# First batch: softmax ahead of the sums of values, and the weights' high part ahead of the low, in a pooled-attention and two-layer kernel

### What does this kernel compute?

```python
k_p = k.reshape(B, H, Sp, 8, D).mean(axis=3)
v_p = v.reshape(B, H, Sp, 8, D).mean(axis=3)
scores = (q @ k_p.T) / sqrt(D)
attn = softmax(scores)                      # max subtracted, sum + 1e-9
x = (attn @ v_p) -> (B*S, H*D)
h = x @ w_in;  x = elu(h) @ w_out           # first block
h = x @ w2_in                               # second block
out = ((a0 + a1 h + a2 h^2 + a3 h^3) / (1 + |b0||h| + |b1| h^2 + 1e-6)) @ w2_out
```

### What was edited?

In the prologue VectorE sums the five pieces of keys, copies the transposed queries out of PSUM (ScalarE did that), takes softmax of all three tiles of queries, and then sums the six pieces of values. TensorE transposes the first two tiles of queries ahead of the keys, into banks that the keys don't use. GpSimd expands the keys in two parts and scales the probabilities ahead of the expansion of the values' remainder. ScalarE's and VectorE's later steps are put in a matching order. In the first unit, and in the two up-projections ahead of it, the twelve matmuls of a slice are reordered: eight with the weights' high part first, each with its own wait for `xa_lo` in slice 0, then a wait for `w_lo`, then four with the low part.

```diff
--- before.py
+++ after.py
@@ -185,6 +185,8 @@
         if pro(b):
             return ((bank_a, bank_b), (acc[0], acc[1]), (acc[2], acc[3]))[i] + (i,)
         return bank_a, bank_b, 0
+
+    q0_bank = (hid[1], acc[0], acc[2])
 
     def pv_bank(b, m):
         return hid[m] if pro(b) else hid[2 + m % 2]
@@ -463,9 +465,7 @@
             def q_transpose0(i):
 
                 pe.wait_ge(q0_in[i], 16)
-                if i == 0:
-                    pe.wait_ge(k2_done, 1)
-                a = att_set(-1, i)[0]
+                a = q0_bank[i]
                 for c in range(KT):
                     last = nc.tensor.transpose(a[:, c * AT:(c + 1) * AT], q_raw0[0:AT, i, c * P:(c + 1) * P],
                                                ident[0:AT, 0:AT])
@@ -515,18 +515,34 @@
 
             def up_a(b, half, f, first_w=False):
 
+                if not (isinstance(b, int) and 2 * b + half == 0 and f < 2):
+                    pe.wait_ge(ga_done, step_no(b, half, f) - 1)
                 if first_w:
-                    pe.wait_ge(w_lo_done, f + 1)
+                    up_a_first(f)
+                    return
                 if f == 0:
                     pe.wait_ge(xa_lo_done, b * 8 + 4 * (half + 1))
-                if not (isinstance(b, int) and 2 * b + half == 0 and f < 2):
-                    pe.wait_ge(ga_done, step_no(b, half, f) - 1)
                 n = 0
                 for c in range(KT):
                     for w, x in ((w_hi, xa_hi), (w_lo, xa_hi), (w_hi, xa_lo)):
                         last = mm(hid[f % 2][:, 0:UN], w[:, f, c * P:(c + 1) * P],
                                   x[half][:, c, :], start=(n == 0), stop=(n == 3 * KT - 1))
                         n += 1
+                last.then_inc(ha_psum, 1)
+
+            def up_a_first(f):
+
+                pe.wait_ge(w_hi_done, f + 1)
+                for c in range(KT):
+                    if f == 0:
+                        pe.wait_ge(xa_lo_done, c + 1)
+                    for x in (xa_hi, xa_lo):
+                        mm(hid[f % 2][:, 0:UN], w_hi[:, f, c * P:(c + 1) * P], x[0][:, c, :],
+                           start=(c == 0 and x is xa_hi), stop=False)
+                pe.wait_ge(w_lo_done, f + 1)
+                for c in range(KT):
+                    last = mm(hid[f % 2][:, 0:UN], w_lo[:, f, c * P:(c + 1) * P], xa_hi[0][:, c, :],
+                              start=False, stop=(c == KT - 1))
                 last.then_inc(ha_psum, 1)
 
             def down_a(b, half, f):
@@ -616,9 +632,10 @@
 
             pe.wait_ge(masks_step, 6)
             keep_busy(BUSY_START)
+            q_transpose0(0)
+            q_transpose0(1)
             keys_transpose(-1)
-            for i in range(NAT):
-                q_transpose0(i)
+            q_transpose0(2)
             for i in range(NAT):
                 scores(-1, 1, i)
             keep_busy(BUSY_SOFTMAX)
@@ -670,11 +687,6 @@
                     rows = slice(e * SMAIN, (e + 1) * SMAIN)
                     nc.scalar.mul(vb_hi[rows, :, e, :], v_sum[rows, 0:KT, :], 1.0 / POOL)
                 nc.scalar.copy(vr_hi[0:AT], v_sum[0:AT, KT:NPT, :]).then_inc(v_hi_done, 1)
-
-            def q_out0(i):
-                act.wait_ge(qt_psum, i + 1)
-                nc.scalar.copy(q_ts[i][:].rearrange("p c t -> p (c t)"),
-                               att_set(-1, i)[0][:, 0:KT * AT]).then_inc(qt_done, 1)
 
             def att_exponent(b, half, i):
                 act.wait_ge(shifted, att_no(b, half, i) + 1)
@@ -804,14 +816,13 @@
             nc.scalar.preload_act_table_set("natural_log_exp_and_others")
             keys_out(-1)
             for i in range(NAT):
-                q_out0(i)
+                att_exponent(-1, 1, i)
+            split_w_hi(0)
+            prob_hi(-1, 1, 0)
+            prob_hi(-1, 1, 1)
             values_hi(-1)
-            for i in range(NAT):
-                att_exponent(-1, 1, i)
-                split_w_hi(i)
-            for i in range(NAT):
-                prob_hi(-1, 1, i)
-            for c in range(NAT, PRE_W - 1):
+            prob_hi(-1, 1, 2)
+            for c in range(1, PRE_W - 1):
                 split_w_hi(c)
             for m in range(KT):
                 x_hi(-1, 1, m)
@@ -904,6 +915,11 @@
                 nc.vector.scalar_tensor_tensor(out=vr[0:AT], in0=vr_hi[0:AT].bitcast(F32), scalar=v_neg[0:AT],
                                                in1=v_sum[0:AT, KT:NPT, :], op0=ALU.mult, op1=ALU.add
                                                ).then_inc(v_lo_done, 1)
+
+            def q_out0(i):
+                dve.wait_ge(qt_psum, i + 1)
+                nc.vector.tensor_copy(q_ts[i][:].rearrange("p c t -> p (c t)"),
+                                      q0_bank[i][:, 0:KT * AT]).then_inc(qt_done, 1)
 
             def q_transpose(b, half, i):
 
@@ -1096,18 +1112,23 @@
             dve.wait_ge(r_mask_step, 1)
             nc.vector.tensor_scalar(r_mask[0:AT], r_mask[0:AT], 1.0 / POOL, None, ALU.mult
                                     ).then_inc(r_mask_step, 1)
-            for j in range(NPIECE):
+            for j in range(NC):
                 pool_piece(-1, j)
-            values_lo(-1)
+            for i in range(NAT):
+                q_out0(i)
             shift_scores(-1, 1, 0)
             shift_scores(-1, 1, 1)
             normalise(-1, 1, 0)
             shift_scores(-1, 1, 2)
             normalise(-1, 1, 1)
             normalise(-1, 1, 2)
+            for j in range(NC, NPIECE):
+                pool_piece(-1, j)
+            prob_lo(-1, 1, 0)
+            values_lo(-1)
             split_w_lo(0)
-            for i in range(NAT):
-                prob_lo(-1, 1, i)
+            prob_lo(-1, 1, 1)
+            prob_lo(-1, 1, 2)
             split_w_lo(1)
             for m in range(KT):
                 x_lo(-1, 1, m)
@@ -1145,10 +1166,12 @@
         def _(pool):
             def keys_expand(b):
 
-                pool.wait_ge(kv_summed, b * NPIECE + (NPIECE + NC))
-                ks = k_sum[:].rearrange("p c (o d) -> p c o d", o=1).to_broadcast([P, NC, 2, D])
-                mk = k_mask[:].rearrange("p c (a o) -> p c a o", o=1).to_broadcast([P, NC, 2, D])
-                nc.gpsimd.tensor_tensor(k_exp[:], ks, mk, ALU.mult).then_inc(k_exp_done, 1)
+                for c0, c1 in ((0, 3), (3, NC)) if pro(b) else ((0, NC),):
+                    pool.wait_ge(kv_summed, b * NPIECE + (NPIECE + c1))
+                    ks = k_sum[:, c0:c1].rearrange("p c (o d) -> p c o d", o=1).to_broadcast([P, c1 - c0, 2, D])
+                    mk = k_mask[:, c0:c1].rearrange("p c (a o) -> p c a o", o=1).to_broadcast([P, c1 - c0, 2, D])
+                    last = nc.gpsimd.tensor_tensor(k_exp[:, c0:c1], ks, mk, ALU.mult)
+                last.then_inc(k_exp_done, 1)
 
             def values_expand(b, g):
 
@@ -1241,10 +1264,10 @@
             pool.wait_ge(masks_step, 8)
             keys_expand(-1)
             pool.wait_ge(r_mask_step, 2)
+            for i in range(NAT):
+                scale_probs(-1, 1, i)
             for g in range(NR):
                 values_expand(-1, g)
-            for i in range(NAT):
-                scale_probs(-1, 1, i)
             for t in range(LAG):
                 ga_split_lo(t, t)
             unit(0, 0)
```

### What does the profiler show before the change?

How to read it: one execution, slowest core, us unless ns; L and a number is a source line. 1 busy time by engine, 2 the same in 40 slices (tenths; PEclk the granted TensorE clock), 3 DMA queues, 4 the chain that set the end, 5 groups by cost and what they waited for, 6 DMA issues and landing times. The chain is left out here.

```text
span 1780.3 us, 30248 instructions
## 1 busy us (share of the span) xinstructions
PE 1735.5 (97%) x10400; PEld 1570.4 (88%) x10400; DVE 1254.1 (70%) x2209; ACT 940.9 (53%) x1752; POOL 532.2 (30%) x529
## 2 busy tenths in 40 slices
PE   6899999999999999999999999999999999999998
PEld 5899999999999999999998887888888888888887
DVE  6875775667756666577636887777777777777775
ACT  3433333333333333333336777676767676767675
POOL 2332332323222323233323333222222222222222
PEclk8999999999999999999999999999999999999999
DMA  8432332323323323243134001010101010101000
GB/s 223 118 77 64 88 79 66 80 64 88 76 64 88 74 68 81 59 93 76 41 105 144 30 1 48 1 48 1 48 1 47 0 47 0 47 0 47 0 24 24
DMA packets 269605, 103.75 MB, mean 58 GB/s; under 512 B 221344, under 2 KB 245920, under 8 KB 269472
## 3 DMA queue, kind: packets, MB, share of 16 engines
q1 hardware_dynamic: 269472, 102.09, 21.9%
HBM read 69.90 MB, written 32.15 MB: 57 GB/s over the span
## 5 line engine op out<-in xcount | busy, mean ns | idle before, releaser
L1183 POOL TENSOR_TENSOR ga_lo<-g_a,ga_hi 128x288 fp32r<-128x288 f32 x256 | 214.3, 837 | 624.6 <-ACT ga_hi L712 624.6
L1192 POOL TENSOR_TENSOR gb_lo<-g_b,gb_hi 128x512 fp32r<-128x512 f32 x144 | 189.4, 1315 | 537.1 <-ACT gb_hi L755 537.1
L527 PE MATMUL hid<-xa_hi,w_hi 128*128 128x288 f32 x1024 | 307.5, 300 | 8.4 <-DVE w_lo L878 7.3
L527 PE MATMUL hid<-xa_hi,w_lo 128*128 128x288 f32 x1024 | 302.0, 295 | 0.0
L527 PE MATMUL hid<-xa_lo,w_hi 128*128 128x288 f32 x1024 | 301.6, 295 | 0.0
L706 ACT ACTIVATE e_a<-e_a 128x288 f32<-128x288 f32 x256 | 113.6, 444 | 337.5 <-DVE e_a L986 336.9
L540 PE MATMUL acc<-ga_hi,w_hi 128*128 128x288 f32 x1024 | 279.5, 295 | 0.0
L541 PE MATMUL acc<-ga_hi,w_lo 128*128 128x288 f32 x1024 | 279.2, 294 | 0.0
L577 PE MATMUL acc<-w_hi,gb_hi 128*128 128x512 f32 x576 | 229.2, 398 | 3.3 <-ACT x_sb L720 2.5
L562 PE MATMUL hid<-xb_hi,w_lo 128*128 128x512 f32 x576 | 227.6, 395 | 0.0
L562 PE MATMUL hid<-xb_hi,w_hi 128*128 128x512 f32 x576 | 227.3, 395 | 0.0
(11 more groups left out here) (122 smaller groups left out, 3336.2 us busy)
## 6 DMA issues: line engine op xcount, KB each, us to landing
p_t<-prob_t SPq DMA_DIRECT2D x135, 96.0 KB, 2.1
pt_lo<-p_t SPq DMA_DIRECT2D x45, 288.0 KB, 2.8
x_t<-x_sb SPq DMA_DIRECT2D x64, 144.0 KB, 1.9
xb_lo<-x_t SPq DMA_DIRECT2D x9, 1024.0 KB, 5.0
out<-out_sb SPq DMA_DIRECT2D x36, 256.0 KB, 2.0
q_raw<-in_q SPq DMA_DIRECT2D x240, 36.0 KB, 1.9
kv_raw<-in_k SPq DMA_DIRECT2D x32, 256.0 KB, 3.9
kv_raw<-in_v SPq DMA_DIRECT2D x64, 128.0 KB, 3.3
```

Of the source, the lines that this page charges most:

```text
L527: last = mm(hid[f % 2][:, 0:UN], w[:, f, c * P:(c + 1) * P], x[half][:, c, :], start=(n == 0), stop=(n == 3 * KT - 1))
L1183: nc.gpsimd.tensor_tensor(ga_lo[:, f % 2, :], g_a[:, f % 2, :], ga_hi[:, f % 2, :].bitcast(F32), ALU.subtract).then_inc(ga_lo_done, 1)
L1192: nc.gpsimd.tensor_tensor(gb_lo[f // 2 % 2][:, f % 2, :], g_b[:, f % 2, :], gb_hi[f // 2 % 2][:, f % 2, :].bitcast(F32), ALU.subtract).the ...
```

### How fast was the old version?

| | |
|---|---|
| median of 3 runs | 1780.4 us (1778.75 to 1781.22) |
| the profiled execution's own time | 1782.0 us |
| its span in the profile | 1780.3 us |
| TensorE busy | 1735.5 us (97%) |
| VectorE busy | 1254.1 us (70%) |
| ScalarE busy | 940.9 us (53%) |
| GpSimd busy | 532.2 us (30%) |
| mean granted clock | 0.995 |

### What was predicted before the run?

The prediction took TensorE as busy throughout steady state, so prologue savings would reach the end: 5.1 + 1.1 - 1.7 = 4.5 us, about 4.7 if the clock recovers early, giving 1775.7 us, range 1773.4 to 1778.0.

### Did it help?

New time over old: 0.9983, so close to no change.

The changed kernel takes 1778.84 us (median of 20 runs, 1775.64 to 1779.9) against 1781.57 us for the kernel before (20 runs, 1778.05 to 1783.49): ratio 0.9983, 95% interval 0.9977 to 0.9989, so 2.7 us less by the medians. The profiled executions have spans of 1777.2 and 1780.3 us, 3.1 us apart. The forecast was 1775.7 us in a range of 1773.4 to 1778.0, counted from the 1780.4 us that three runs of the kernel before had shown.

What follows compares the result with a forecast made beforehand.

Steps and rivals of the forecast that it cites:

- 5.1 us from the prologue: Prologue, before the first unit: the first product with values comes near 34.0 us instead of 39.06, 5.1 us earlier.
- 1.1 us from the reordered matmuls: First unit: eight of twelve matmuls run before a weight's low part, winning about 1.1 us once, at the last wait.
- 1.7 us for the half clock: Product with values: after idling from about 28 to 34 us, TensorE's half speed delays the last x_lo by about 1.7 us.
- The chain of softmax: Prologue, VectorE: softmax took 23.95 to 31.93 us, 8.0 us, so after the change it ends near 22.2 us.
- the six value sums: Prologue, VectorE: six value sums of about 1 us each follow softmax, to 28.2 us, with all values landed by then.
- the start of the chain: Prologue: key sums end near 9.7 us and the scores should be there at about 14.2 us.
- VectorE's 0.4 us at the start: Start of the first unit: VectorE's own 0.4 us wait for TensorE would go, but the half-clock delay takes it along.
- time taken off the prologue should come off the end: Whole kernel: TensorE is busy 20.00 of 20 us in steady state, so a prologue gain should shorten the end.
- The case named as the strongest against the forecast: Prologue: queries or scores several microseconds late, half clock through both first up-projections (another 2 us); ends near 1778.5 us.

### Why was the prediction right in direction and wrong in size?

The forecast was 1775.7 us, 4.7 us or so less than before; measured were 1778.84 against 1781.57 us, 2.7 us less. Of the 3.1 us between 1775.7 and 1778.84, 1.2 are the starting value: the kernel before took 1781.57 us and not the 1780.4 us that the forecast counted from. **The main cause of the measured outcome: the prologue came out 6.5 us earlier, and 3.0 us of that were given back in the first unit, in one wait of VectorE for the next batch's first keys.** The lead over the kernel before is 6.47 us in front of that sum and 3.41 us behind it, and stays there. With the sum moved one step later the wait was gone and the ratio to the kernel before went from 0.9983 to 0.9959 (some 4 us by the medians, 2.4 us between executions of like kind); with the keys' loads put ahead of the last four slices of weights, and nothing else, it was gone as well and the ratio 0.9966. The same move of the sum in the kernel before, where nobody waits, gave 1.0002.

The forecast added 5.1 us from the prologue and 1.1 us from the reordered matmuls, took off 1.7 us for the half clock, and let all of it reach the end.

Step by step:

- **Softmax ahead of the values brings the first product with values forward by 5.1 us: right mechanism, too small.** It came 7.8 us earlier (39.06 to 31.29 us). The chain of softmax took 12.45 to 20.43 us, 8.0 as forecast, and the six value sums 5.74 us against 6; of the 2.7 us that it was off, 1.8 are the start of the chain, forecast at 14.2 us. In the kernel before TensorE did part of the scores at a granted clock of 0.50 (14 to 16 us), and the 24 matmuls took 4.4 us; with the queries' transposes ahead it stayed at 1.00 all through, and they took 3.2. Part of it is chance: in four other profiled executions with this prologue the chain began between 12.99 and 14.17 us and the product between 31.90 and 33.01.
- **TensorE's idle stretch costs 1.7 us by half clock: right.** The matmuls of that product started 0.24 us apart, and from its start to the end of the last `xa_lo` it took 5.1 us (31.29 to 36.42) instead of 3.3 (39.06 to 42.38): 1.8 us. The Trainium skill, "TensorE: Matmul & The Clock Gate", section "Why this matters for your kernels", advises against idle gaps between bursts of matmuls for this reason, and the trace agrees: after 6.95 us of idle time the product ran at a granted clock of 0.50. But with 50 filler transposes in the gap, which bring the clock to 1.00, the kernel took 1780.35 us (ratio 0.9998): it was no loss that reached the end, since VectorE only waited longer for the keys, 5.92 us, and went on when they had landed.
- **VectorE's 0.4 us at the start, which the forecast let the half clock swallow: it was won**, 0.5 us (last `xa_lo` to first `elu_min`, 2.0 before and 1.5 after). So the first unit began 7.8 - 1.8 + 0.5 = 6.5 us earlier, where the forecast had 5.1 - 1.7 = 3.4.
- **Another 1.1 us at the last wait of TensorE for `w_lo`, from the eight matmuls that it can now do ahead of it: wrong, nothing came.** This step took the last wait for `w_lo` for the end of the stretch that VectorE paces. TensorE next waits on VectorE for the low part of the probabilities; with the reordered matmuls alone on the kernel before, that wait grew from 0.33 to 1.38 us, VectorE's lead stayed at 0.4 us, and the ratio was 0.9995 (0.9986 to 1.0004).
- **The step that failed in the mechanism: "time taken off the prologue should come off the end".** 3.0 us of it did not. The step followed TensorE and VectorE and left out who feeds VectorE in the first unit. The trace of before had the signs: the DMA share is 1.11 from 38 to 50 us and falls to 0.11 at 53 us, the two key loads are issued behind the last weights at 47.76 us, and VectorE takes the first sum at 56.71. The keys landed at about 53.3 us after the change, so 56.71 - 53.3 = 3.4 us was the most that the prologue could give, however early it ended; it ended 6.5 us earlier. The Trainium skill, "DMA: Bandwidth & Descriptors", section "Queues, rings and completion order", says that each DMA engine takes the descriptors of a ring in their order; the kernel with the loads put ahead of four slices of weights agrees, as its keys were there by 51.49 us and the 3.0 us wait was gone.
- **What the number owes to luck.** The prologue gave 3.1 us more than forecast, and the wait that the forecast didn't have took 3.0 us back, so the first unit went on with the 3.4 us of the forecast for a reason that isn't the forecast's. What was left to miss is mostly the 1.1 us that the reordered matmuls didn't bring, 0.3 us lost further down (the spans are 3.1 us apart) and the starting value.
- The case named as the strongest against the forecast (1778.5 us by late queries and a long half clock) has the measured time almost to the point, by luck, and a cause that didn't occur: the scores came earlier than forecast, and the half clock was over by 36 us.

VectorE was the engine that set the pace in both kernels, so TensorE's 2.85 us of idle time behind the keys and its clock of 0.50 at 57 us add nothing to the 3.0 us: the lead doesn't shrink further there.

Open: with the 50 filler transposes the kernel is slower than the changed one (0.9998 against 0.9983). In the profiled executions its keys landed at 55.3 us instead of 53.3, because SyncE, busy with the weights, issued their loads 2.0 us later. The filler isn't shown to be the cause: with the sum moved one step later and no filler the loads were issued later still, at 49.69 us, and the DMA stayed busy until 56 us. The changed kernel was not timed beside these, so whether it would have been gated as late there stays open.

### What carries over to other kernels?

When a stage is pulled forward, look for the first instruction behind it that waits on something whose time doesn't move with the stage, here a load behind the weights in one queue; the slack there (56.7 us minus the landing at 53.3) is the most that the stage can give. Line up the starts of the same instruction in both traces and subtract: a lead that falls at one instruction and is flat on both sides names the cause. An engine's wait that gets shorter is worth something only if that engine isn't held again by the same other engine a few steps on.

### What did the runs show of the hardware that was not expected?

- The DMA phase of the prologue doesn't repeat to the microsecond. With the same code up to there, the first product with values began at 31.29 us in the changed kernel and at 33.01 us in the one with the later sum, and the eight issues of the first value loads took 6.42 and 7.47 us.
- Between the small loads and the rest of the weights the DMA engines run empty for a moment: with the later sum their share is 0.51, 0.05 and 0.54 in the three microseconds from 32 to 35 us, with the weights issued from 32.57 us on.
- The 20 runs of the changed kernel fall in two groups, 1775.64 to 1776.98 and 1778.51 to 1779.9 us, and those with the keys' loads ahead as well, four from 1771.08 to 1772.89 and four from 1775.70 to 1775.94. In the eight profiled executions a difference of that size arises in one place, the second block. From VectorE's instruction number 48 to number 280 on `p_b<-p_b,coef,hid` (counted from 0; all in the second block) it takes 648.25 to 648.28 us in six of the eight profiled executions and 645.04 and 645.07 in the other two, the reordered matmuls alone and the keys' loads ahead, which are of the lower group by their times. TensorE is busy all through it and the granted clock is 1.00 in both kinds; in the other two the matmuls only follow each other 0.5% faster. These are the changed kernel and the one with the loads ahead, in the columns of the earlier trace rows:

```profile
1200.00:1600.00 400.00, 400.00 (x1718) 322.07 (x1717) 300.63 (x430) 280.98 (x464) 115.57 (x89) 1.00 0.06 21
```

```profile
1200.00:1600.00 400.00, 400.00 (x1727) 324.41 (x1726) 299.40 (x430) 283.56 (x468) 115.32 (x89) 1.00 0.07 23
```

What makes an execution one or the other isn't known, and that the groups are these two kinds is shown for the profiled executions alone. A median of few runs can be off by up to 3 us by it, more than the whole change.
